# A second pair of PSUM banks in the last unit, padding rows written during that unit, and idle products ahead of two stages

## The diff under test

In the last unit, odd pairs of hidden blocks use banks 6 and 7 (B_Y and B_T), and from the second pair on a first product waits for the terms of the pair before the last, not of the last. Padding is written during that unit: all eight writes come from SyncE, at positions from the counts of six units, with 7 x 128 rows for each expert, where there were 128 rows from the final counts, four writes each from SyncE and ScalarE. GpSimd waits for the padding ahead of the scatters of the last two units. The experts' first rows are loaded ahead of the first weights, where they were loaded behind them. TensorE makes 24 idle products ahead of the first attention, once the weak chunks are marked, and 16 ahead of the experts' first rows.

```diff
--- before.py
+++ after.py
@@ -36,6 +36,7 @@
     CAP = NTOK + 128
     NPLAN = NTOK // 128 + E + 2
     NW2 = 4
+    NPAD = UNITS * TT + 1
     ROW = DM + 2
     NSTATE = NC - 1
     LEAD = 1
@@ -271,7 +272,10 @@
 
             return a[:, 2 * (j % 2):2 * (j % 2) + 2, :]
 
-        H2 = PB[:, 0:2, 0:BLK]
+        def hidden(j, att):
+
+            n = B_H[0] if att or j % 2 == 0 else B_Y
+            return PB[:, n:n + 2, 0:BLK]
 
         def tile_pairs(eng):
 
@@ -288,11 +292,12 @@
         def before_route(eng, n, name):
             eng.wait_ge(s_rd, LEAD + n * NRS + RIDX[name])
 
-        def pad_rows(eng, half):
-
-            for e in range(half, E, 2):
-                p = eng.value_load(padi[0:1, e:e + 1], min_val=0, max_val=E * CAP - 128)
-                eng.dma_start(xs[bass.ds(p, 128), :], padrow).then_inc(s_pw, 16)
+        def pad_rows(eng):
+
+            for e in range(E):
+                p = eng.value_load(padi[0:1, e:e + 1], min_val=0, max_val=E * CAP - NPAD * 128)
+                eng.dma_start(xs[bass.ds(p, NPAD * 128), :].rearrange("(a r) n -> r a n", r=128),
+                              padrow.rearrange("p (o n) -> p o n", o=1).to_broadcast([128, NPAD, ROW])).then_inc(s_pw, 16)
 
         def load_second(eng, e, s):
             eng.dma_start(W2[:, e % NW2, :, :], w2[e].rearrange("(k p) n -> p k n", p=128)).then_inc(s, 16)
@@ -452,7 +457,7 @@
 
 
             sp.wait_ge(s_pad, 2)
-            pad_rows(sp, 0)
+            pad_rows(sp)
             sp.wait_ge(s_pad, 4)
             sp.wait_ge(s_w2a, 16 * NW2)
             sp.sem_inc(s_w2, NW2)
@@ -552,6 +557,7 @@
                         sent(u - 2)
 
             def last_ffn():
+                pool.wait_ge(s_pw, 16 * E)
                 unit(B, 0, prep=False, att=False)
                 scatter(NU - 1)
                 sent(NU - 1)
@@ -698,8 +704,9 @@
                 act.wait_ge(s_ln, 2 * n + 2)
                 f(pair(ms, j), pair(ms, j), ACT.Exp, scale=-1.0).then_inc(s_rq, 1)
 
-            def front(v, j):
+            def front(v, j, att):
                 n = v * NP + j
+                H2 = hidden(j, att)
                 act.wait_ge(s_h, n + 1)
                 if not (isinstance(v, int) and v == 0 and j < 2):
                     act.wait_ge(s_g, LEAD + n - 1)
@@ -725,7 +732,7 @@
                     if routes and j == 4:
                         route2(u - 2)
                     if ffn:
-                        front(u - 1, j)
+                        front(u - 1, j, att)
                     other.until(spot(j + ahead, AFTER_F))
                     if att and 2 * j + 1 < STEPS:
                         attention(b, h, 2 * j + 1)
@@ -791,8 +798,6 @@
               ACT.Copy).then_inc(s_wn, 1)
             units(act, unit, last_ffn)
 
-            act.wait_ge(s_pad, 2)
-            pad_rows(act, 1)
             act.wait_ge(s_pad, 4)
 
             def load_first(j, n):
@@ -807,10 +812,10 @@
                 f(xgT, PB[:, B_T, 0:DM].rearrange("p (k t) -> p k t", k=KT), ACT.Copy).then_inc(s_tc, 1)
 
             n2 = tile_pairs(act)
+            act.wait_ge(s_pw, 16 * E)
+            act.wait_ge(s_sc, 16 * (NTOK // 128))
+            load_rows(0)
             load_first(0, 0)
-            act.wait_ge(s_sc, 16 * (NTOK // 128))
-            act.wait_ge(s_pw, 16 * E)
-            load_rows(0)
             act.wait_ge(s_xg, 16)
             load_first(1, 1)
             act.wait_ge(s_tt, LEAD + 1)
@@ -1114,6 +1120,8 @@
             def last_ffn():
                 V.memset(padrow[:, 0:DM + 1], 0.0)
                 V.memset(padrow[:, DM + 1:DM + 2], 65536.0).then_inc(s_pad, 1)
+                dve.wait_ge(s_rd, LEAD + (NU - 2) * NRS)
+                V.tensor_copy(padi[:, :], cnt[:, :]).then_inc(s_pad, 1)
                 unit(B, 0, prep=False, att=False)
                 copy_x2(NU - 1)
                 route_a(NU - 1)
@@ -1214,7 +1222,6 @@
 
 
             dve.wait_ge(s_rd, LEAD + NU * NRS)
-            V.tensor_copy(padi[:, :], cnt[:, :]).then_inc(s_pad, 1)
             V.tensor_tensor(pacc[:, :], cnt[:, :], eoff[:, 0, :], ALU.subtract).then_inc(s_pl, 1)
             dve.wait_ge(s_pl, 1)
             V.tensor_scalar(padf[:, :], pacc[:, :], 1.0 / 128, 63.4 / 128, ALU.mult, ALU.add).then_inc(s_pl, 1)
@@ -1349,14 +1356,15 @@
                     pe.wait_ge(s_gx, (g + 1) * 16)
                 recurrence(pe, u, run)
 
-            def first_product(v, h, j):
+            def first_product(v, h, j, att):
 
                 n = v * NP + j
+                H2 = hidden(j, att)
                 if not (isinstance(v, int) and v == 0 and j == 0):
-                    pe.wait_ge(s_t3, LEAD + n)
+                    pe.wait_ge(s_t3, LEAD + n - (0 if att or j == 0 else 1))
                 for i in (2 * j, 2 * j + 1):
                     for k in range(KT):
-                        ins = mm(PB[:, B_H[i % 2], 0:BLK], win_sb[:, k, i * 128:(i + 1) * 128], xT[:, h, k, :],
+                        ins = mm(H2[:, i % 2, :], win_sb[:, k, i * 128:(i + 1) * 128], xT[:, h, k, :],
                                  start=(k == 0), stop=(k == KT - 1))
                 ins.then_inc(s_h, 1)
 
@@ -1397,6 +1405,9 @@
                     pe.wait_ge(s_wo, 16)
                     pe.wait_ge(s_win, 16)
                 for j in range(NP):
+                    if not ffn and j == 0:
+                        pe.wait_ge(s_bad, u + 1)
+                        keep_busy(24)
                     if att and j == 0:
                         pe.wait_ge(s_lq, (u + 1) * STACKED)
                         pe.wait_ge(s_lk, (u + 1) * STACKED)
@@ -1410,7 +1421,7 @@
                     if routes and j == RANK:
                         ranks(u - 2)
                     if ffn:
-                        first_product(u - 1, 1 - h, j)
+                        first_product(u - 1, 1 - h, j, att)
                     if att and 2 * j + 1 < STEPS:
                         attention(b, h, 2 * j + 1)
                     if ffn and j > 0:
@@ -1427,6 +1438,11 @@
                 second_product(NU - 1, NP - 1)
                 ranks(NU - 1)
 
+            def keep_busy(n):
+
+                for _ in range(n):
+                    mm(PB[:, B_X2[0], 0:128], ones[:, :], ident[:, :], start=True, stop=True)
+
             def wout_en():
 
                 pe.wait_ge(s_set, 8)
@@ -1447,6 +1463,7 @@
             units(pe, unit, last_ffn)
 
             pe.wait_ge(s_pad, 4)
+            keep_busy(16)
             def rows_t():
                 for k in range(KT):
                     ins = tr(PB[:, B_T, k * 128:(k + 1) * 128], xg[:, k * 128:(k + 1) * 128])
```

## What the kernel has to compute

```python
# 1: decayed linear attention, complex decay a, real values
for t in range(S):
    new_re = ar * S_re - ai * S_im
    new_im = ar * S_im + ai * S_re
    S_re, S_im = (new_re + kv, new_im)
    y[:, :, t] = np.einsum('bhd,bhde->bhe', q[:, :, t], S_re)
# 2: feed-forward with a rational activation
h = x @ w_in
P = a[0] + a[1] * h + a[2] * h**2 + a[3] * h**3
Q = 1.0 + np.abs(b[0]) * np.abs(h) + np.abs(b[1]) * h**2
x2 = (P / (Q + 1e-06)) @ w_out
# 3: top-1 routing by cosine similarity, then the experts
expert_idx = np.argmax(logits, axis=1)
gate_w = probs[np.arange(N), expert_idx]
for e in range(E):
    mask = expert_idx == e
    h = np.maximum(x2[mask] @ w1[e], 0.0)
    out[mask] = gate_w[mask, None] * (h @ w2[e])
```

## The kernel as it stood

| | |
|---|---|
| measured time | 1192.05 us |
| profiled execution: time, span | 1191.01 us, 1189.2 us |
| granted TensorE clock, mean | 0.966 |
| TensorE products busy | 1063.5 us (89%) |
| VectorE, ScalarE, GpSimd busy | 644.0, 545.7, 164.7 us |
| time before the first attention product | 67.2 us |
| last unit, first product's start to the last second product's end | 750.0 to 838.2 us |
| routing of the last tokens up to the experts' first product | 838.2 to 867.05 us |
| experts | 867.05 us to the end |

### Profiler output for the unedited kernel

The page is one execution under the profiler, slowest core; times in us unless marked ns, Lnnn a source line. Parts: engine busy times, 40 slices in busy tenths (PEclk is TensorE's granted clock), DMA queues, the critical chain, the costliest instruction groups (busy, mean ns, idle before and its releaser), DMA issues.

```text
span 1189.2 us, 15625 instructions
## 1 busy us (share of the span) xinstructions
PE 1063.5 (89%) x5234; PEld 771.5 (65%) x5235; DVE 644.0 (54%) x1084; ACT 545.7 (46%) x723; POOL 164.7 (14%) x112
## 2 busy tenths in 40 slices
PE   1557999999999899999999999998279999999997
PEld 1546766666676566666566666544167887788775
DVE  4875399598598499689689635455201111111111
ACT  6442476776686587677687444555100110011000
POOL 3231021011121021022022000000000000000000
PEclk9999899999999899999999999999689999999999
DMA  9755204505405402601700800300377555545554
GB/s 274 225 116 89 73 1 80 101 5 95 102 1 94 108 0 59 141 0 43 157 1 10 198 1 1 127 0 21 118 249 255 178 187 189 187 160 192 187 183 139
DMA packets 62171, 129.22 MB, mean 109 GB/s; under 512 B 4883, under 2 KB 47524, under 8 KB 61344
## 3 DMA queue, kind: packets, MB, share of 16 engines
q1 hardware_dynamic: 37872, 59.09, 21.9%
q10 hardware_dynamic: 20912, 60.00, 15.2%
q0 software_dynamic: 3328, 9.47, 2.1%
HBM read 98.55 MB, written 11.83 MB: 93 GB/s over the span
## 4 chain that ended last, share of the span: by engine, by line
PE 58%; DVE 26%; issue 6%; ACT 5%; DMA 3%; SPq 1%; ACTq 0%; DVEq 0%; POOL 0%; POOLq 0%
PE PB L1359 15%; PE PB L1481 12%; PE PB L1470 12%; PE PB L1372 9%; DVE ST L855 4%; DVE mw L1062 3%; DVE mt L1063 3%; PE PB L1299 3%; PE PB L1314 2%; PE PB L1278 2%; DVE ST L889 2%; DVE ST L849 2%; PE PB L1310 2%; DVE mt L1065 2%; DMA re_sb<-xs 1%
## 5 line engine op out<-in xcount | busy, mean ns | idle before, releaser
L1359 PE MATMUL PB<-xT,win_sb 128*128 128x384 f32 x768 | 276.8, 513 | 15.0 <-DVE mt L1065 14.9
L1372 PE MATMUL PB<-wout_sb,g_sb 128*128 128x392 f32 x768 | 267.0, 497 | 5.1 <-DVE g_sb L1073 5.1
L1359 PEld LDWEIGHTS PB<-xT,win_sb 128*128 128x128 f32 x768 | 148.6, 200 | 113.5 <-DVE mt L1065 19.0
L1372 PEld LDWEIGHTS PB<-wout_sb,g_sb 128*128 128x128 f32 x768 | 143.2, 192 | 101.1 <-DVE g_sb L1073 7.1
L1470 PEld LDWEIGHTS PB<-im_sb,win_sb 128*128 128x128 f32 x1344 | 157.3, 195 | 9.3 <-issue 2.1
L1470 PE MATMUL PB<-im_sb,win_sb 128*128 128x128 f32 x1344 | 157.5, 278 | 1.8 <-issue 1.8
L1481 PE MATMUL PB<-ST,tmp 128*128 x448 | 150.9, 491 | 0.0
L1062 DVE SCALAR_TENSOR_TENSOR mw<-mw,coef,PB 128x768 f32<-128x768 f32 x64 | 64.4, 1006 | 111.7 <-ACT mt L582 111.7
L1481 PEld LDWEIGHTS PB<-ST,tmp 128*128 128x128 f32 x448 | 83.8, 192 | 52.8 <-issue 1.5
L582 ACT ACTIVATE mw<-PB,coef 128x768 f32<-128x768 f32 x64 | 57.6, 899 | 118.5 <-PE PB L1359 118.2
L582 ACT ACTIVATE tmp<-PB 128x512 f32<-128x512 f32 x28 | 16.7, 597 | 206.8 <-PE PB L1470 206.8
(11 more groups left out here) (165 smaller groups left out, 1270.5 us busy)
## 6 DMA issues: line engine op xcount, KB each, us to landing
win_sb<-w ACTq DMA_DIRECT2D x30, 1536.0 KB, 6.4
ST<-tmp SPq DMA_DIRECT2D x48, 193.5 KB, 5.2
ST<-tmp SPq DMA_DIRECT2D x48, 192.0 KB, 7.9
ST<-w ACTq DMA_DIRECT2D x4, 1536.0 KB, 9.4
ST<-w SPq DMA_DIRECT2D x4, 1536.0 KB, 10.8
re_sb<-xs ACTq DMA_DIRECT2D x29, 193.0 KB, 2.6
re_sb<-re_t SPq DMA_DIRECT2D x8, 576.0 KB, 5.3
im_sb<-im_t SPq DMA_DIRECT2D x8, 576.0 KB, 7.0
```

Source lines behind the costliest of these rows:

```text
L1359: ins = mm(PB[:, B_H[i % 2], 0:BLK], win_sb[:, k, i * 128:(i + 1) * 128], xT[:, h, k, :], start=(k == 0), stop=(k == KT - 1))
L1372: ins = mm(PB[:, B_X2[t], 0:DM + E], g_sb[:, i % NG, t * 128:(t + 1) * 128], wout_sb[:, i, :], start=(i == 0), stop=(i == NF - 1))
```

## Timing with the edit

New time over old: 0.9886, so faster.

The changed kernel takes 1178.26 us, the median of 4 runs (1174.81 to 1181.02), beside 1191.57 us before (4 runs): ratio 0.9886, 95% interval 0.9852 to 0.992. That is 13.3 us less by the medians, and 9.5 to 17.6 us by the interval. The profiled execution took 1176.05 us, with a span of 1174.3 us.

What follows compares the result with a forecast made beforehand. The prediction took TensorE's work to bound most of the program, with the last unit held by waits for its only pair of banks. Banks 6, padding 3.5 and idle products 0.5 summed to 10 us less: 1182 us, range 1175 to 1188.

Steps and rivals of the forecast that it cites:

- The banks, forecast as 6 us: Last unit's cycle between hidden pairs: second banks end the wait, seven cycles gain 0.7 to 1.0 us each.
- The forecast's better case: Last unit: a cycle of 7.9 us where TensorE no longer stalls, beside 8.26 at most and 8.98 before.
- The tail after the last first product stays.: Last unit, behind its last first product: the time there was to stay as it was.
- The padding, forecast as 3.5 us: After routing: scatter releases the row load four microseconds earlier; 3.5 us counted, since first weights share DMA engines.
- The idle products, forecast as 0.5 us: Experts' start: slow clock expected to remain, 0.5 us; ahead of attention the gap loses the clock, 0.
- The way to the other side: Last unit: 11.1 MB of padding at 110 GB/s delays copies and routing some 20 us, 1200 us; slower 0.09.
- The sum: Whole kernel: 6 + 3.5 + 0.5 = 10 us less, giving 1182 us.

## Looking back

### Why the prediction was right, and where its terms were off

**The main cause.** The second pair of banks in the last unit takes 7.13 us off it. Without it, TensorE could not start a pair of hidden blocks until ScalarE and VectorE had read the only two banks: it was 8.98 us from pair to pair, 0.89 of them idle. With it the pairs alternate, and the cycle is 7.82 us, just the two products one behind the other (3.87 + 3.95). Every profile with second banks shows 55.7 us from the first product of pair 0 to that of pair 7, every one without them 62.8. The banks alone brought the kernel from 1191.51 to 1183.92 us, 7.6 of the 13.3 us. The second cause is the padding: moved on its own, with the order of the experts' first loads changed, it brought 1191.51 to 1187.68 us, 3.8 less.

**The banks, forecast as 6 us.** The mechanism was right, the size a little low. The step that was off took 4.15 and 4.11 us, recorded durations of the two products, as what the new cycle could take at most. Recorded durations of products that follow each other overlap, by some 0.16 us here, so their sum counts that time twice. The kernel after shows it:

```profile
765.76 4.03 PE L1367 MATMUL PB<-xT,win_sb 128*128 128x384 f32 x12
769.63 4.11 PE L1380 MATMUL PB<-wout_sb,g_sb 128*128 128x392 f32 x12
773.58 4.03 PE L1367 MATMUL PB<-xT,win_sb 128*128 128x384 f32 x12
```

The second product is still recorded with 4.11 us, and yet the next one starts 3.95 us behind it. From start to start the two take 3.87 and 3.95 us, which the chain of the kernel before showed already in the unit ahead. The forecast's better case, a cycle of 7.9 us, would have been 1.08 us less than 8.98 and was entered as 1.0. Instead of 0.7 to 1.0 us, six of the seven cycles gained 1.05 to 1.16: the first fell from 8.95 to 7.90 us, most others from 8.98 to 7.82. Of such a 1.16 us some 0.89 were idle time, 0.16 the overlap that the wait had kept off, and 0.10 a first product slower behind the wait (3.97 us from start to start, now 3.87). The seventh gained only 0.35, since the ranks' products of the routing (0.14 + 0.66 us), which ran inside the wait before, now stand on the chain.

**"The tail after the last first product stays."** In the profiled pair it shrank by 1.5 us, since the last second product took 4.22 us for 5.73. The banks don't bring this: the kernel with banks alone shows 5.82 us, and the one with padding alone 4.22. Of the five profiles with the early padding four show 4.22 us, of the three without it none, so a link with the padding isn't excluded by one profile of each kernel. But the whole change with the experts' first loads in the other order is the same program up to there, and it shows 5.80. So the clock in this tail differs between executions of the same instructions.

**The padding, forecast as 3.5 us.** Held: 3.69 us from the final counts to the experts' first product, 3.8 us for the padding alone. That stretch is 17.7 to 18.6 us in every profile with the late padding and 14.6 to 15.6 in every one with the early. I had expected that the rows would be released some four microseconds earlier and that the weights, no longer first, would then be what is waited for; the rows are issued 4.8 us earlier behind the counts (6.81 us for 11.62), and the chain shows the weights landing last, at 853.66. The weights kept their time, issued 7.87 us behind the counts for 7.73 before. That they no longer stand ahead of the rows has cost nothing that can be measured: with the weights first again the kernel takes 1178.35 us for 1178.26, because the rows are then the ones that land late, at 853.3.

**The idle products, forecast as 0.5 us.** Not contradicted: the runs can't tell it from nothing. Alone they changed 1191.89 us to 1191.45, ratio 0.9993 with an interval that contains 1. In the whole change, leaving them out cost 2.1 us, within the spread; so a gain between nothing and 1.9 us stays open. The reason I gave was that the clock is lost in the gap behind them. The gaps had other sizes than forecast. At the experts' start the rows landed at 848.0, before the idle products ended at 848.8, and not 3 us behind them, and the weights landed 4.9 us behind them, not 7. Ahead of attention they ended at 64.6 and not near 61, 3 us before the rows; the first eight score products behind that gap took 1.31 us for 1.77, the next eight 2.09 as before. With 20 more products in the gap at the experts' start the first product there fell from 7.25 to 5.60 us, so the gap was the reason for the slow clock. It was not the whole reason why the time gained nothing. The time was given back in a wait of 2.40 us for rows by DMA, because the experts' start is bound by loads. The Trainium skill, in "TensorE: Matmul & The Clock Gate" (Part 1), says that the throttled state is the default and that activity releases it. This agrees with the idle products, whose first 32 instructions at the experts' start took 5.76 us in the kernel with more of them, at a granted clock of 0.59 (843 to 849), while the next 40 took 4.63 at 1.00 (849 to 854).

**The way to the other side.** I gave a chance to padding writes slow enough, 110 GB/s, to hold up the scatters. They ran at 356 to 365 GB/s, and the scatter of the unit before started at 817.11, within 1 us of its positions. The estimate of 156 GB/s came from eight writes of 193 KB, issued one behind another over 4.4 us, each of which took 4.3 to 4.9 us to land; at 361 GB/s such a write would last 0.5 us. So the figure was mostly issue and latency and says little of what a large write does. Its 1.54 MB should also read 1.58, since the profile's KB are 1024 bytes: 160 GB/s and 69 us, which alters nothing in the argument.

**The total.** The sum was 10 us, the medians give 13.3 and the parts run alone add to 7.6 + 3.8 + 0.4 = 11.8. The remaining 1.5 us are below what the runs resolve: the interval of the whole change alone reaches from 9.5 to 17.6 us, and the same kernel before gave 1186.5 to 1193.6 us over 15 runs. The profiled pair's 14.9 us contain about 1 us before the last unit, and some 2.7 us of clock behind its last first product (1.51 and 1.24). With banks alone the experts' first product took 7.32 us, and with the whole change and the other load order 8.52, so this too comes and goes between profiles.

### What to carry to other kernels

When a producer waits for its only buffer to be drained, take its cycle with a second buffer from the distance between starts in a stage where nothing holds it, not from the sum of recorded durations, which overlap; and look in a stage that comes last for resources that an earlier stage has given up, as two banks here. Writes whose final place is bounded early can be made too large and early, where the DMA engines are idle and a later write covers the excess. A clock won by idle work at a stage's start is worth only what the next wait, here for DMA, leaves of it.

### What the runs showed of the hardware

The granted clock of a stretch can be missing from the record. Busy time and granted clock (after the length: PE, PEld, DVE, ACT, POOL, clock, DMA share, GB/s) of the kernel before, and then of the kernel after:

```profile
90.00:110.00 20.00, 15.82 (x75) 14.91 (x75) 14.30 (x17) 6.19 (x8) 3.67 (x1) 1.00 0.25 48
```

```profile
90.00:110.00 20.00, 15.82 (x75) 14.91 (x75) 14.23 (x19) 6.51 (x8) 3.16 (x1) 0.50 0.24 42
```

The same 75 instructions take the same 15.82 us, under a clock given as 1.00 in the one and 0.50 in the other. Both ran at the lower level, 1.2 GHz: eight score products take 2.08 us at 91.90 in the kernel before and 0.92 us later, and sixteen products of the attention's state take 3.65 us at 94 to 95 in both kernels and 1.72 later. So the mean clock of a kernel (0.966 before, 0.945 after) did not compare like with like, and the lower figure belongs to the faster kernel. The Trainium skill warns in "TensorE: Matmul & The Clock Gate" (Part 1, the note "HAM trace caveats") that the events of the clock gate in a trace have been seen to be unreliable; here durations settle it.

The large padding writes, repeated rows from SBUF to HBM, run at 356 to 365 GB/s, and the experts' loads reach up to 423 GB/s in slices of the kernel after. The Trainium skill, "DMA: Bandwidth & Descriptors" (Where 436 GB/s comes from), puts about 358 GB/s as the HBM side's limit per core and 435 as that of the fabric, and says that the first binds between HBM and SBUF. The writes come within 2% of it, though no run here shows that this limit is what holds them. The loads lie above it and below the second, and there the measurement decides.

Units in the middle of the program, which the change doesn't touch, start up to 5 us apart from profile to profile (the one that began at 396.8 us before began at 393.9 to 398.9 in the others). With four runs a kernel, single parts of 2 us can't be told from this.
